# A bias stage divided anew between two engines, and buffers that begin at a multiple of 128 bytes

## What was changed

- The division by psi_i is moved behind the sum: the table is multiplied by w1 once, the cut becomes a maximum with a value for each row (psi * -b1 on VectorE, one scalar and one operation; bias psi * b1 on ScalarE, no scale by partition), and the staging copy multiplies by 1/psi for each row.
- ScalarE makes 3 hidden tiles in even rounds and 2 in odd ones; VectorE makes 9 and 10.
- The first q and k are split by ScalarE (high parts, behind round 0) and VectorE (low parts, behind the last round; the very last of them at the head of the attention). GpSimd only sets constants.
- The loads of the second pair's q and k move from the bias stage to the attention, between its late bias tiles.
- A small buffer at the right end holds the one-column tiles, and each buffer whose size is not a multiple of 128 bytes is followed by a spare, so all begin at multiples of 128 bytes.

```diff
+WORD, GRAIN, ALIGN = 4, 32, 128
...
-    inv_psi = sb(ctx, "inv_psi", [P, S // GR], F32)
-    slope = sb(ctx, "slope", [P, S // GR], F32)
+    psi = sb(ctx, "psi", [P, S // GR], F32)
+    floor = sb(ctx, "floor", [P, S // GR], F32)
+    lift = sb(ctx, "lift", [P, S // GR], F32)
+    inv_psi = sb(ctx, "inv_psi", [P, GROUPS], F32)
+    row_scale = sb(ctx, "row_scale", [P, GROUPS], F32)
...
-    shift = [sb(ctx, f"shift{i}", [P, 1], F32) for i in range(2)]
+    shift = [sb(ctx, f"shift{i}", [P, 1], F32) for i in range(3)]
...
-    ACT_STEPS = [3, 0, 0]
+    ACT_STEPS = (3, 0, 0), (2, 0, 0)
+    ACT_STEPS_OF_TWO = sum(steps[0] for steps in ACT_STEPS)
...
-    def slope_of(n, k, j):
-        return slope[:, bass.ds(n * (KINDS * STEPS) + (k * STEPS + j), 1)]
...
+    def row_of(by_row, n, k, j):
+        return by_row[:, bass.ds(n * (KINDS * STEPS) + (k * STEPS + j), 1)]
...
-        with sp.Fori(0, EARLY // 4) as m:
-            store_rounds(m)
-        for h in range(2):
-            att.load_qk(sp, 1, h, False)
...
-        att.prepare(pool, 0, 0)
-        att.prepare(pool, 0, 1)
...
-            act.activation(stage[parity][k][:, :, :], bias_ps[k][:, :, 0:HS], ACT.Identity, bias=shift[min(k, 1)][:, :],
-                           scale=float(D) ** 0.5).then_inc(bias_staged[k], 1)
...
-                act.activation(hidden[parity][0][j][:, :], table_window(n, 0, j), ACT.Relu, bias=b1c,
-                               scale=slope_of(n, 0, j)).then_inc(act_hidden[0], 1)
...
+            sp.dma_start(psi[:, :], ins["psi"]).then_inc(consts_in, 16)
+            sp.dma_start(inv_psi[:, :], ins["inv_psi"]).then_inc(consts_in, 16)
+            sp.dma_start(w1b1[:, :], ins["w1b1"]).then_inc(consts_in, 16)
...
+                act.activation(stage[parity][k][:, :, :], bias_ps[k][:, :, 0:HS], ACT.Identity, bias=shift[2 if k else parity][:, :],
+                               scale=row_scale[:, bass.ds(n * KINDS + k, 1)]).then_inc(bias_staged[k], 1)
...
+                    if j < ACT_STEPS[parity][0]:
+                        act.activation(hidden[parity][0][j][:, :], table_window(n, 0, j), ACT.Relu,
+                                       bias=row_of(lift, n, 0, j)).then_inc(act_hidden[0], 1)
...
+            groups(0, 0, 0)
+            for h in range(2):
+                att.first_high_parts(act, h)
+            act.wait_ge(shift_ready, 3)
...
-                for j in range(ACT_STEPS[k], STEPS):
-
-                    last = dve.tensor_scalar(hidden[parity][k][j][:, :], table_window(n, k, j), slope_of(n, k, j),
-                                             neg_b1[:, :], ALU.mult, ALU.max)
...
+            dve.wait_ge(consts_in, 16 * 3)
+            dve.tensor_scalar(neg_b1[:, :], b1c, -1.0, None, ALU.mult).then_inc(neg_ready, 1)
+            dve.tensor_scalar(lift[:, :], psi[:, :], b1c, None, ALU.mult).then_inc(bounds_ready, 1)
+            dve.tensor_scalar(row_scale[:, :], inv_psi[:, :], float(D) ** 0.5, None, ALU.mult).then_inc(bounds_ready, 1)
+            dve.wait_ge(neg_ready, 1)
+            dve.tensor_scalar(floor[:, :], psi[:, :], neg_b1[:, :], None, ALU.mult).then_inc(bounds_ready, 1)
+            dve.wait_ge(table_in, 16)
+            dve.tensor_scalar(table[:, :], table[:, :], w1c, None, ALU.mult).then_inc(table_ready, 1)
+            dve.wait_ge(bounds_ready, 3)
+            dve.wait_ge(table_ready, 1)
...
+                    for j in range(ACT_STEPS[parity][k], STEPS):
+
+                        last = dve.tensor_scalar(hidden[parity][k][j][:, :], table_window(n, k, j), row_of(floor, n, k, j),
+                                                 None, ALU.max)
...
+            att.low_part_k(dve, 0, 0)
+            att.low_part_q(dve, 0, 0)
+            att.low_part_k(dve, 0, 1)
...
-        self.warm = sb(top, "warm", [P, 1], F32)
+        self.warm = warm
...
-    def prepare(self, pool, n, h):
-        self.high_part(pool, n, h, False, True)
-        self.high_part(pool, n, h, True, True)
-        self.low_part_k(pool, n, h)
-        pool.wait_ge(self.k_low_ready, n * 2 + h + 1)
-        self.low_part_q(pool, n, h)
+    def first_high_parts(self, act, h):
+
+        act.wait_ge(self.qk_in[h], 16)
+        act.activation(self.q_parts[h][:, 0:S], self.raw_q[h], ACT.Copy).then_inc(self.high_ready, 1)
+        act.activation(self.k_high[h][:, :], self.raw_k[h], ACT.Copy).then_inc(self.high_ready, 1)
...
-    neg_max = sb(ctx, "neg_max", [P, TILES], F32)
-    total = sb(ctx, "total", [P, TILES], F32)
-    guarded = sb(ctx, "guarded", [P, TILES], F32)
-    inv_total = sb(ctx, "inv_total", [P, TILES], F32)
+    by_row = sb(ctx, "by_row", [P, 4, TILES], F32)
+    neg_max, total, guarded, inv_total = (by_row[:, i, :] for i in range(4))
...
-        for s in range(TILES):
-            if s % NQ >= EARLY_TILES:
-                att.load_bias(sp, 0, s, True, 0)
+        for h in range(2):
+            for qt in range(EARLY_TILES, NQ):
+                att.load_bias(sp, 0, h * NQ + qt, True, 0)
+            att.load_qk(sp, 1, h, False)
...
+        att.low_part_q(dve, 0, 1)
...
-        self.quarter = sb(ctx, "quarter", [P, 1], F32, "right")
+        self.quarter = quarter
...
-            return ctx.enter_context(nc.sbuf_tensor(name, shape, dtype, side=side))
+            tensor = ctx.enter_context(nc.sbuf_tensor(name, shape, dtype, side=side))
+            spare = -int(np.prod(shape[1:])) * WORD % ALIGN // GRAIN * GRAIN
+            if spare and name != "small":
+                ctx.enter_context(nc.sbuf_tensor(f"{name}_spare", [P, spare // WORD], F32, side=side))
+            return tensor
...
+        small = sb(top, "small", [P, (ALIGN - GRAIN) // WORD], F32, "right")
...
-            with nc.Block() as block:
-                bias_phase(nc, block, sb, sem_of, ins, bias_scratch, att)
+            att = Attention(nc, sb, sem_of, top, shared, ins, bias_scratch, X, small[:, 0:1])
+            bias_phase(nc, sb, sem_of, ins, bias_scratch, att)
...
-    inv_psi = (1.0 / np.log1p(pos)).astype(np.float32).reshape(S // GR, GR).T
-    return np.repeat(log_table, HID, axis=0), np.repeat(inv_psi, HID, axis=0)
+    psi = np.log1p(pos).astype(np.float32)
+    by_group = np.repeat((1.0 / psi).astype(np.float32).reshape(GROUPS, ROWS).T, H, axis=0)
+    return np.repeat(log_table, HID, axis=0), np.repeat(psi.reshape(S // GR, GR).T, HID, axis=0), by_group
```

More of the change, by code:

```diff
@@ L103, in bias_phase @@
     shift_zero = sem_of("p0_shift_zero")
-    slope_ready = sem_of("p0_slope_ready")
+    neg_ready = sem_of("p0_neg_ready")
+    bounds_ready = sem_of("p0_bounds_ready")
+    table_ready = sem_of("p0_table_ready")
     shift_sum = sem_of("p0_shift_sum")
@@ L170, in _ @@
[L170 to L174, removed]
-        att.prepare(pool, 0, 0)
-        att.prepare(pool, 0, 1)
[L178 to L186, removed]
-            act.activation(stage[parity][k][:, :, :], bias_ps[k][:, :, 0:HS], ACT.Identity, bias=shift[min(k, 1)][:, :],
-                           scale=float(D) ** 0.5).then_inc(bias_staged[k], 1)
[L190 to L194, removed]
-                act.activation(hidden[parity][0][j][:, :], table_window(n, 0, j), ACT.Relu, bias=b1c,
-                               scale=slope_of(n, 0, j)).then_inc(act_hidden[0], 1)
[L197 to L219, removed]
-            for k in range(KINDS):
[L221 to L224, removed]
-                for j in range(ACT_STEPS[k], STEPS):
-                    last = dve.tensor_scalar(hidden[parity][k][j][:, :], table_window(n, k, j), slope_of(n, k, j),
-                                             neg_b1[:, :], ALU.mult, ALU.max)
[L229 to L266, removed]
+    def row_of(by_row, n, k, j):
+        return by_row[:, bass.ds(n * (KINDS * STEPS) + (k * STEPS + j), 1)]
@@ new lines, in bias_phase, with _, store_round, stage_out @@
+    with nc.Block() as block:
+        @block.sync
+        def _(sp):
+            sp.dma_start(table[:, :], ins["log_table"]).then_inc(table_in, 16)
+            sp.dma_start(psi[:, :], ins["psi"]).then_inc(consts_in, 16)
+            sp.dma_start(inv_psi[:, :], ins["inv_psi"]).then_inc(consts_in, 16)
+            sp.dma_start(w1b1[:, :], ins["w1b1"]).then_inc(consts_in, 16)
+            sp.dma_start(w2rep[:, :], ins["w2rep"]).then_inc(w2_in, 16)
+            sp.wait_ge(w2_zero, 1)
+            for g in range(GR):
+                sp.dma_start(w2blk[g * HID:(g + 1) * HID, g, :], ins["w2"]).then_inc(w2_in, 16)
+            for h in range(2):
+                att.load_qk(sp, 0, h, True)
+            att.load_values(sp, 0, 0, True)
+            att.load_values(sp, 1, 1, True)
+            def store_round(n, parity):
+                for k in range(KINDS):
+                    sp.wait_ge(bias_staged[k], n + 1)
+                    sp.dma_start(scratch[bass.ds(n * (KINDS * ROWS) + k * ROWS, ROWS), :, :],
+                                 stage[parity][k][:, :, :].rearrange("p a b -> p (a b)")
+                                 ).then_inc(bias_stored[parity][k], 16)
```

(113 more changed lines are left out.)

31 lines of the change are left out of this document (1 added, 30 removed).

## The program it belongs to

```python
def _attn_ref(q, k, v, w1, b1, w2):            # B, H, S, D = 4, 8, 576, 64; 32 hidden units
    scores = scale * np.matmul(q, k.transpose(0, 1, 3, 2))
    psi_rel = np.log1p(np.abs(pos[:, None] - pos[None, :]))
    psi_i = np.log1p(np.maximum(pos[:, None], 1.0))
    x = (psi_rel / psi_i)[..., None]
    h = np.maximum(x @ w1 + b1, 0.0)
    scores = scores + (h @ w2).transpose(2, 0, 1)[None]
    attn = softmax(scores)
    return np.matmul(attn, v)

def _moe_ref(x, w_in, w_out):                  # 2304 tokens, 512 -> 2048 -> 512
    h = x @ w_in
    return (h * np.cos(h)) @ w_out

def _moe2_ref(x, w_gate, w_val, w_out, rms_g): # 512 -> 1536 -> 512
    xn = x / np.sqrt(np.mean(x * x, -1, keepdims=True) + 1e-6) * rms_g
    g = xn @ w_gate
    return (g / (1 + np.exp(-g)) * (xn @ w_val)) @ w_out
```

## The kernel as it stood

| what | before |
|---|---|
| median of 3 executions (lowest to highest) | 1201.35 us (1201.28 to 1202.7) |
| the profiled execution: its time, its span | 1201.84 us, 1200.1 us |
| TensorE busy over the span | 1169.4 us (97%) |
| first matmul of the attention, and TensorE's idle time before it | at 68.23 us, 2.93 us |
| VectorE busy in 30 to 60 us | 30.00 us, 62 instructions |
| ScalarE busy in 30 to 60 us | 29.86 us, 43 instructions |
| TensorE busy in 30 to 60 us | 22.95 us |
| DMA engines' busy share in 30 to 60 us | 0.79 |
| GpSimd busy in 0 to 10, 10 to 20, 20 to 60 us | 2.92, 7.56, 0.00 us |
| ScalarE's hidden tile (scale and bias by partition), mean | 860 ns |
| ScalarE's staging copy (constant scale, bias by partition), mean | 734 ns |

### One profiled run, no edit

How to read it: one execution, slowest core, us unless ns; L and a number is a source line. 1 busy time by engine, 2 the same in 40 slices (tenths; PEclk the granted TensorE clock), 3 DMA queues, 4 the chain that set the end, 5 groups by cost and what they waited for, 6 DMA issues and landing times.

```text
span 1200.1 us, 21725 instructions
## 1 busy us (share of the span) xinstructions
PE 1169.4 (97%) x7464; PEld 1082.0 (90%) x7464; DVE 669.1 (56%) x1540; ACT 495.4 (41%) x1034; POOL 487.1 (41%) x513
## 2 busy tenths in 40 slices
PE   5779999999999999999999999999999999999998
PEld 2257777777799999999999999999999999999998
DVE  8978888888979857566575787642020020200201
ACT  6967877877833333333333333111111121211211
POOL 3047777777775432524242352851111111111111
PEclk9989999999999999999999999999999999999999
DMA  5753525252234100000000010430000000000000
GB/s 174 246 168 127 180 81 189 100 168 91 68 97 128 32 1 1 0 0 0 0 0 0 0 44 26 120 100 27 1 1 26 0 26 0 0 26 0 26 0 26
DMA packets 46536, 69.08 MB, mean 58 GB/s; under 512 B 3712, under 2 KB 27424, under 8 KB 46496
## 3 DMA queue, kind: packets, MB, share of 16 engines
q1 hardware_dynamic: 46496, 68.60, 18.0%
HBM read 53.25 MB, written 15.34 MB: 57 GB/s over the span
## 4 chain that ended last, share of the span: by engine, by line
PE 60%; issue 29%; POOL 5%; DVE 3%; DVEq 1%; DMA 1%; ACT 0%; POOLq 0%; SPq 0%
PE banks L519 7%; PE banks L844 7%; PE banks L846 7%; PE banks L845 7%; PE bank L844 6%; PE bank L846 6%; PE bank L845 6%; PE bank L561 6%; PE bank L545 5%; POOL product_low L1456 5%; PE bank L567 2%; DVE hidden L227 2%; DVEq L227 1%; PE bank L541 1%; DVE hidden_last L227 1%
## 5 line engine op out<-in xcount | busy, mean ns | idle before, releaser
L844 PE MATMUL banks<-x_high,w_high_rest 128*128 128x384 f32 x672 | 226.7, 337 | 0.0
L845 PE MATMUL banks<-x_low,w_high_rest 128*128 128x384 f32 x672 | 226.1, 336 | 0.0
L846 PE MATMUL banks<-x_high,w_low_rest 128*128 128x384 f32 x672 | 226.0, 336 | 0.0
L1456 POOL TENSOR_TENSOR product_low<-X,product_high 128x384 fp32r<-128x384 f32 x72 | 73.0, 1014 | 346.5 <-ACT product_high L1399 346.5
L1437 DVE TENSOR_TENSOR X<-X,banks 128x384 f32<-128x384 f32 x72 | 39.7, 552 | 300.2 <-PE banks L846 300.1
L1239 POOL TENSOR_TENSOR product_low<-g,product_high 128x384 fp32r<-128x384 f32 x96 | 103.4, 1077 | 224.2 <-ACT product_high L1112 223.6
L844 PE MATMUL bank<-product_high,w_high_rest 128*128 128x384 f32 x480 | 161.9, 337 | 0.0
L846 PE MATMUL bank<-product_high,w_low_rest 128*128 128x384 f32 x480 | 161.7, 337 | 0.0
L845 PE MATMUL bank<-product_low,w_high_rest 128*128 128x384 f32 x480 | 161.3, 336 | 0.0
L666 DVE CUSTOM_DVE_ANT_0 probs<-banks,bias 128x576 f32<-128x576 f32 (+1 forms) x160 | 119.6, 747 | 21.0 <-PE banks L519 11.9
L614 ACT ACTIVATE probs<-probs,neg_max 128x576 f32<-128x576 f32 (+1 forms) x160 | 123.3, 771 | 11.3 <-DVE neg_max L666 10.2
(11 more groups left out here) (111 smaller groups left out, 2536.9 us busy)
## 6 DMA issues: line engine op xcount, KB each, us to landing
raw_qk<-in_qk SPq DMA_DIRECT2D x32, 576.0 KB, 3.7
bias_scratch<-bias_stage SPq DMA_DIRECT2D x36, 288.0 KB, 3.2
bias<-bias_scratch SPq DMA_DIRECT2D x32, 288.0 KB, 3.2
w_raw<-in_w_out SPq DMA_DIRECT2D x28, 256.0 KB, 2.6
values<-in_v SPq DMA_DIRECT2D x16, 320.0 KB, 4.0
w_raw<-in_w_in SPq DMA_DIRECT2D x16, 256.0 KB, 2.8
out_t<-X SPq DMA_DIRECT2D x5, 768.0 KB, 3.5
w_raw<-in_w_gate SPq DMA_DIRECT2D x12, 256.0 KB, 3.1
```

Source lines behind the costliest of these rows:

```text
L844: nc.tensor.matmul(out, high, x_high, start=start, stop=False)
L845: nc.tensor.matmul(out, high, x_low, start=False, stop=False)
L846: return nc.tensor.matmul(out, low, x_high, start=False, stop=stop)
L1456: pool.tensor_tensor(sl[f % 2][:, :], s, sh[f % 2][:, :].bitcast(F32), ALU.subtract).then_inc(s_split, 1)
```

## Expected

The bias stage, bound by VectorE, holds up everything until 68.23 us, so its savings come off the end. Terms -5.2 - 3.5 + 2.2 + 0.5 = -6.0 us gave 1195.0 us, between 1187 and 1199.5.

## On the chip

Faster: a run takes 0.59% less time than it did.

The changed kernel took 1195.28 us (median of 6, 1193.11 to 1196.07) against 1201.66 us for the kernel before (median of 6). The ratio is 0.9941, with a 95% interval of 0.9931 to 0.9951: some 7 us, or 0.6%, faster by the ratio; the two medians lie 6.4 us apart. The profiled execution has a span of 1194.3 us, 5.8 us less than the one before.

The account below looks back on a forecast made before the run.

Parts of the forecast that it names:

- The steady rounds: Bias stage: VectorE's one-scalar operation starts each 0.43 us, a round takes 4.1 us, saving 3.5 us over eleven rounds.
- GpSimd beside VectorE: Bias stage, rounds 0 and 1: q and k splitting leaves GpSimd, taking 4.7 us off round 1 and 0.5 off round 0.
- ScalarE's new work: Bias stage: ScalarE's four high parts fill its wait for the shift, with perhaps 0.5 us of delay.
- The first tile: Bias stage start: one more load and small tables move VectorE's first tile from 5.00 to near 7.2 us, +2.2 us.
- The loads at the border: Second pair's q and k loaded later: no term in the main sum, a 2 us delay only on the slower side.
- slower case: VectorE keeps 0.49 us a tile (+2.9 us), later q and k loads cost 2 us: 1203.5 us; slower had 0.05.
- Alignment: Layers and attention: should do little, as matmuls with head and rest weights both take 337 ns; no term in the sum.

Follow-up runs that it names:

- packed layout: The changed kernel with buffers packed as before (multiples of 32 bytes), but rest weights, high and low behind one another, at a multiple of 128: 1202.81 us, ratio 1.0008.
- aligned layout: The changed kernel with rest weights 128 bytes later, at an odd multiple of 128, buffers behind moved by 256 bytes: 1203.19 us, ratio 1.0013.

## Review

### Why the prediction held for the total and missed in some of its steps

The main cause of the measured gain is VectorE's time in the bias stage, which sets when the attention can start: the attention's first matmul came at 62.53 us and not at 68.23 us. The rest is where the operands of TensorE's matmuls begin in the two feed-forward layers, which took 868.8 us and not 870.8 us. Together they are 7.7 us; 1.9 us were lost again in the attention. The forecast was 1195.0 us, and 1195.28 us were measured, in part by luck: the 2.0 us of the layers and the 1.9 us of the attention, neither of which the forecast counted, cancel, and within the bias stage too little from GpSimd's work (some 3.0 us for 4.7) is made up for by an earlier start (+1.24 us for +2.2) and by the cheaper tile (some 4.2 us for 3.5).

**The steady rounds: right.** VectorE makes most of the bias's hidden tiles, nine in each round before and nine and ten in turn now. The forecast was that VectorE's operation with one scalar would start each 0.43 us instead of 0.49, and that a round would take 4.1 us with half a tile more. Two rounds took 8.16 us. With a second scalar and a second maximum put back into the same instruction, the busy time of a tile went from 0.45 to 0.51 us, the attention started 5.6 us later, and the kernel took 1199.72 us, a ratio to the kernel before of 0.9978 against 0.9941.

**GpSimd beside VectorE: the mechanism right, its worth mis-sized.** The forecast took 4.7 us off round 1 and 0.5 us off round 0, less 0.5 us for ScalarE's new work. Rounds 0 and 1 together gave 3.65 us, of which the cheaper tile is some 0.65 us (18 tiles of 0.49 us less 19 of 0.43), which leaves some 3.0 us for a forecast of 4.7. With GpSimd splitting q and k again, VectorE's tiles did take 5.7 us more, but the attention started only 3.3 us later. What the sum left out is TensorE. Without GpSimd in the way VectorE ran ahead of TensorE's sums of round 0, which began at 9.67 us instead of 8.00, because ScalarE's table load (1.28 us) and its first tiles now come behind the scaled table. The 48 matmuls of that round took 5.65 us (5.46 us in the kernel before), where steady rounds do 16 in 1.18 us; why they are slower isn't shown, as the granted clock reads 1.00 in both stretches. VectorE has one set of last hidden tiles and can't write it again before these sums are done: the profile shows it idle for 2.10 us, ended by them. The forecast had no term for this; the 0.5 us that it did put down were for ScalarE's new copies, which aren't in the chain of waits there. The Trainium skill, in "SBUF — State Buffer", section "Who interferes with whom", says that VectorE in a mode with two ports contends with GpSimd, and that the one that is second is fully blocked. The trace agrees that VectorE is held up, 0.94 us a tile beside GpSimd (3.77 us for four) against 0.45 us without it; in which mode it runs, no run here shows.

**The first tile: mis-sized, on the safe side.** +2.2 us were forecast, +1.24 us measured. The four small tables and the scaled one took from 4.75 to 6.24 us with overlapping starts, 1.5 us instead of 1.8, and the constants landed only 0.14 us later although one more load went ahead of them.

**The loads at the border: wrong, they were taken to be free in the likeliest case.** From the attention's first matmul to that of the layers it took 263.0 us instead of 261.1 us (262.1 to 263.1 us in five more kernels with the same bias stage and attention; 262.0 us with the buffers aligned and nothing else changed, so a part of it may not be these loads). The second pair's q and k could no longer be loaded in the bias stage, as the first pair's low parts are made from the same buffer at its very end; they landed 6.48 us after their issue, and GpSimd waited 3.63 us for them. With that load cut to 16 columns the stretch fell to 260.5 us, below all of these; the kernel took 1193.55 us, which by itself isn't clear of 1195.28. The forecast named this delay only in its slower case, at 2 us. Beside it, a store that was issued behind six loads of bias tiles took 6.70 us and held ScalarE's last three copies. TensorE's last sums were done at 59.36 us and the last copy started at about 60.3 us, so some 0.9 us went there; this is worked out from the timeline and was not tried.

**Alignment: wrong.** The layers' weights lie in three buffers, "head", "rest" and "tail"; the rest weights began 32 bytes behind a multiple of 128 bytes. "Alignment should do little" rested on one pair of rows, 337 and 337 ns for matmuls of x_high with rest and with head weights. That was the pair whose mean hid it: the head group holds the few matmuls that wait for the features (up to 552 ns). The pair with product_high in the same answer showed 337 against 335 ns, and the medians 336 against 334. A few tenths of a per cent are nothing in a stage with slack, but in the layers TensorE is busy for 866.6 of 871 us. Alignment alone gave a ratio of 0.9980, and the layers took 868.9 us. With the rest weights back at their old place, and one pair of product buffers 128 bytes further on, the layers took 871.4 us. The rest weights' matmuls with x_high, which stayed where it was, had a median of 336 ns again; the head weights, which stayed too, had 336 ns instead of 334 with product_high, of whose two buffers one had moved. So both the weights' start and that of the streamed operand count, and how the 2 us divide between them isn't shown.

It is not the multiple of 128 that counts, though. The places below are counted from the start of the stack by the sizes of the buffers:

| rest weights begin at (high, low), remainder by 256 | layers, us | kernel, ratio to before |
|---|---|---|
| 0, 0 (the change) | 868.8 | 0.9941 |
| 0, 0 (alignment alone) | 868.9 | 0.9980 |
| 32, 32 (before) | 870.8 | 1 |
| 32, 32 (new bias stage alone) | 871.2 | 0.9950 |
| 32, 32 (old place, all else at multiples of 128) | 871.4 | 0.9959 |
| 32, 160 | 876.5 | 1.0009 |
| 128, 128 (packed layout) | 877.0 | 1.0008 |
| 128, 128 (aligned layout) | 877.1 | 1.0013 |

In the change the rest weights happen to begin at even multiples of 128. With them at odd ones, and all behind them moved by 256 bytes, the layers take 8.3 us more (877.1 less 868.8 us), more than the new bias stage gives. The tail weights do begin at an odd multiple in the change: a median of 337 ns, and 334 ns in the kernel where they begin at an even one. The Trainium skill, in "SBUF — State Buffer", section "Operand start alignment", asks only for a start at a multiple of the element size, and says that this is about legality, not speed. All eight layouts are legal by it, and they differ by 8.3 us. Why an odd multiple costs more than a start 32 bytes behind an even one stays open; durations of weight loads don't show it (a median of 188 ns in each of these traces).

### What to carry to other kernels

Where one engine is busy for hundreds of us, half a nanosecond an instruction is worth a run (here 2.0 us over some 5000 matmuls): move its operands' buffers by 32, 128 and 256 bytes and compare the medians of all groups, not the mean of one. Look up which buffers lie behind the one that is moved, as they move with it. When what held the busiest engine up is taken away, look for the next engine in the round that can't keep pace at the start, and when work is moved to a stage's end, ask which buffer it keeps in use for longer: here it pushed the next load into the next stage.

### What the runs showed of the hardware that was not expected

- Matmuls of 384 columns took a median of 334, 336 or 337 to 338 ns by the place of their weights, with the streamed operand (x_high) in one place; a buffer at an odd multiple of 128 bytes (from the start of the stack) was worse than one 32 bytes behind an even multiple. With the weights in one place, a streamed operand of which one pair of buffers had moved by 128 bytes had a median of 336 ns instead of 334.
- A tensor_scalar of 128 x 576 on VectorE started each 0.43 us with one scalar by partition and one operation, and each 0.49 us with two of each, by the merged rows less the duration of one.
- The scale by partition in ScalarE's copy from PSUM cost 95 ns (734 to 829 ns mean); without it the hidden tile fell from 860 to 777 ns.
- One trace is not enough to place half a microsecond: in six kernels with the same bias stage and attention the attention's first matmul came at 61.7 to 62.9 us, and the layers' first at 324.7 to 325.5 us.
